# Gated linear attention into two expert layers: one Newton factor, split weights, load order

## The chip, the cores and the metric

The kernel runs on one core of a Trainium2 chip. The metric is the device time of one execution in microseconds (us), median of several runs. Engine names in the rows: PE is TensorE (PEld its weight loads), DVE is VectorE, ACT is ScalarE, POOL is GpSimd, SP is SyncE; a "q" behind a name is that engine's sequencer or DMA queue.

## What is computed

```python
for t in range(S):                                   # q, k, v, alpha: 4 x 8 heads x 768 x 48
    state = alpha[:, :, t, :, None] * state + einsum('bhd,bhe->bhde', k[:, :, t], v[:, :, t])
    y[:, :, t] = einsum('bhd,bhde->bhe', q[:, :, t], state)
x = y as 3072 tokens x 384
h = x @ w_in                                         # 384 x 2048
P = a[0] + a[1]*h + a[2]*h**2 + a[3]*h**3
Q = 1 + |b[0]|*|h| + |b[1]|*h**2
x2 = (P / (Q + 1e-6)) @ w_out                        # 2048 x 384
h = x2 @ w_in2
out = (h * tanh(log(1 + exp(h)))) @ w_out2
```

## The kernel before, in words

**Attention.** The sequence is cut in 24 steps of 128 tokens (`STEPS`; six per batch element), all eight heads at once, in pairs of heads on 112 partitions. For step c VectorE multiplies up the decays (`scan`, L643), ScalarE makes an estimate of their inverse as exp(-ln d) (`inverse_decay`, L476 and L478), and VectorE makes it exact with a Newton step: `newton_a` (L660) is d times the estimate, `newton_b` (L665) is (that - 2) times the estimate, `decayed_q` (L671) multiplies with -q. `decayed_k` (L652) is k times the decay. TensorE transposes k (`transpose_k`, L319), makes `scores` (L331), the new state (`new_state`, L342, L346) and the output (`y_begin` L359 from the old state, `y_end` L373 from the masked scores). VectorE masks the scores (`mask`, L681), scales the state (`decayed_state`, L693), and `x_high`, `x_low` (L495, L700) part the output into a rounded and a remaining piece, which six small DMAs (`lay_x`, L229) lay into X, the input of the first layer.

**Layers.** Tokens go in 6 tiles of 512, the 2048 hidden features in 16 blocks, so 96 blocks n per layer (n = 0 to 95 the first, 96 to 191 the second). Each fp32 product is made of three of parts: high x high, high x low, low x high (`block_in`, L398 to L400, nine matmuls of 512 columns; `block_out`, L416 to L418, nine more, six or seven blocks later). Between them for the first layer: `rational` on ScalarE (L510, L513, L515), the product of Q's parts on GpSimd (L197, "q"), `numerator` on VectorE (L712 then L716, which reads what L712 wrote), `invert` on ScalarE (L529, L531), `correction`, `quotient`, `corrected` on VectorE (L737, L745, L755), `g_high` (ScalarE, L538), `g_low` (VectorE, L760). The second layer has `mish` (L520), `clamp`, `n_of_e`, `weighted` (L721, L726, L731), and its `quotient` in L749.

**Order.** Every engine's program is written by hand and runs in order. Five steps (0 to 4) run ahead of the first block; then each group of four blocks n to n+3 carries step c = 4 + n/4 of the attention, up to n = 76 ("a base" n). `block_in(n)` has two PSUM banks in turn there and waits for the numerator of block n-2. GpSimd's waits in L184 to L196 hold its product q(n) until VectorE has ended a named operation.

**Weights.** A chunk f (128 x 768: the parts of w_in and w_out for one block) is split into WH (rounded, ScalarE L499) and WL (the rest). For the first layer ScalarE writes -WH into WL (L502) and GpSimd's queue adds the chunk to it once more from memory (`add_raw`, L178, an accumulating DMA); nine chunks ahead of the loop, seven at the points of `SPLITS1`. For the second layer the chunk is loaded into LOW, which lies on WL, and VectorE subtracts (`w_low`, L705), at the points of `SPLITS2`. SyncE's queue issues all other loads in order, among them `load_alpha`, `load_kq`, `load_v`, `load_w` and `lay_x` (L207, L216, L224, L234, L229); each waits there for what it needs.

## Time and profile before

| | us |
|---|---|
| median of 3 runs | 972.81 (972.76 to 974.23) |
| the profiled execution | 971.28 |
| its span | 969.5 |

The profile is of one execution. Busy times of TensorE come from overlapping, pipelined matmuls. In the timeline a row is a run of like instructions: start, length, engine, line, operation, output and inputs, count, and in brackets the engine's idle time ahead of it with what ended it. Where one VectorE instruction follows another without a wait, its start lies 0.08 us ahead of the end of the one before.

### The profile page before, as it was taken

The page shows a single profiled execution, that of the slowest core. Times are in us where ns is not written, and L with a number is a line of the kernel's source. Part 1 is how long each engine was busy: PE and PEld are TensorE (multiplying, and loading weights), DVE is VectorE, ACT ScalarE, POOL GpSimd, SP SyncE. Part 2 cuts the span into 40 slices and gives each one's busy share as a digit, 9 for nine tenths or more (in the row PEclk, how much of TensorE's full clock was granted, in tenths as well). Part 3 has the DMA queues.
Part 4 walks back from the last instruction along what each step waited for, and adds up shares of the span by engine and source line. Part 5 has one row for each costly group of instructions (what it writes and reads, how often), then busy time and mean ns, then how long its engine had stood idle before and what let it go on. Part 6 is the DMA issues. An engine that isn't in the chain of part 4 may idle for free.

```text
span 969.5 us, 14077 instructions
## 1 busy us (share of the span) xinstructions
PE 911.5 (94%) x5126; PEld 739.7 (76%) x5126; DVE 878.6 (91%) x1027; ACT 666.4 (69%) x836; POOL 140.6 (14%) x123
## 2 busy tenths in 40 slices
PE   7557999999999999999999988899999999999997
PEld 7435778877778778878878766788888888888885
DVE  6549999999999999999888999999999999999995
ACT  3739987887877887787897775565555555655552
POOL 0212332222222222222223200000000000000000
PEclk9869999999999999999999999999999999999999
DMA  9984442223322223320214320010010010000000
GB/s 277 258 211 96 86 102 55 53 68 83 96 54 53 86 55 84 73 79 17 82 39 141 98 82 1 33 59 6 1 66 1 1 66 0 33 1 1 34 1 32
DMA packets 41588, 64.62 MB, mean 67 GB/s; under 512 B 4656, under 2 KB 26160, under 8 KB 41520
## 3 DMA queue, kind: packets, MB, share of 16 engines
q1 hardware_dynamic: 38640, 55.86, 20.3%
q0 software_dynamic: 2304, 6.29, 3.6%
q10 hardware_dynamic: 576, 1.57, 0.5%
q8 instruction: 41, 0.67, 0.3%
q14 instruction: 27, 0.22, 0.1%
HBM read 44.83 MB, written 9.44 MB: 56 GB/s over the span
## 4 chain that ended last, share of the span: by engine, by line
PE 51%; DVE 25%; issue 6%; ACT 6%; DMA 6%; SPq 4%; POOL 2%; DVEq 0%; POOLq 0%; ACTq 0%
PE PS L398 8%; PE PS L399 8%; PE PS L400 8%; PE PS L416 8%; PE PS L417 8%; PE PS L418 8%; DVE T L755 4%; DMA LD<-akq 4%; DVE T L745 4%; DVE T L737 3%; POOL T L197 2%; DVE GL L760 2%; SPq L229 2%; DVE T L712 2%; DVE SM L681 1%
## 5 line engine op out<-in xcount | busy, mean ns | idle before, releaser
L398 PE MATMUL PS<-X,WH 128*128 128x512 f32 x576 | 231.7, 402 | 11.3 <-DVE WL L705 7.3
L416 PE MATMUL PS<-GH,WH 128*128 128x512 f32 x576 | 225.3, 391 | 6.2 <-DVE GL L760 4.1
L399 PE MATMUL PS<-X,WH 128*128 128x512 f32 x576 | 225.4, 391 | 0.0
L400 PE MATMUL PS<-X,WL 128*128 128x512 f32 x576 | 225.4, 391 | 0.0
L417 PE MATMUL PS<-GL,WH 128*128 128x512 f32 x576 | 224.4, 390 | 0.0
L418 PE MATMUL PS<-GH,WL 128*128 128x512 f32 x576 | 224.4, 390 | 0.0
L538 ACT ACTIVATE GH<-T 128x1024 fp32r<-128x1024 f32 x96 | 101.7, 1059 | 136.0 <-DVE T L755 133.1
L197 POOL TENSOR_TENSOR T<-T 128x512 f32<-128x512 f32 x96 | 125.5, 1310 | 374.1 <-DVE T L745 126.7
L398 PEld LDWEIGHTS PS<-X,WH 128*128 128x128 f32 x576 | 108.6, 189 | 41.3 <-DVE WL L705 9.5
L416 PEld LDWEIGHTS PS<-GH,WH 128*128 128x128 f32 x576 | 108.4, 188 | 31.5 <-DVE GL L760 6.2
L529 ACT ACTIVATE T<-T,CA 128x1024 f32<-128x1024 f32 x96 | 110.4, 1150 | 30.6 <-POOL T L197 27.6
L400 PEld LDWEIGHTS PS<-X,WL 128*128 128x128 f32 x576 | 108.6, 188 | 23.3
L418 PEld LDWEIGHTS PS<-GH,WL 128*128 128x128 f32 x576 | 108.3, 188 | 22.7
L417 PEld LDWEIGHTS PS<-GL,WH 128*128 128x128 f32 x576 | 108.4, 188 | 22.3
L737 DVE SCALAR_TENSOR_TENSOR T<-T 128x1024 f32<-128x1024 f32 x96 | 116.8, 1217 | 8.5 <-ACT T L531 8.5
L399 PEld LDWEIGHTS PS<-X,WH 128*128 128x128 f32 x576 | 108.7, 189 | 20.6
L760 DVE TENSOR_TENSOR GL<-T,GH 128x1024 fp32r<-128x1024 f32 x96 | 117.0, 1218 | 5.9 <-ACT GH L538 5.9
L755 DVE SCALAR_TENSOR_TENSOR T<-T 128x1024 f32<-128x1024 f32 x96 | 117.2, 1221 | 0.4
L531 ACT ACTIVATE T<-T 128x1024 f32<-128x1024 f32 x96 | 102.0, 1062 | 3.1
L520 ACT ACTIVATE T<-PS 128x512 f32<-128x512 f32 x96 | 55.9, 588 | 64.4 <-PE PS L400 64.4
L716 DVE SCALAR_TENSOR_TENSOR T<-T,CA,PS 128x512 f32<-128x512 f32 x96 | 71.7, 747 | 10.3
L513 ACT ACTIVATE T<-T,CA 128x512 f32<-128x512 f32 x96 | 78.5, 817 | 3.2
(70 smaller groups left out, 1002.6 us busy)
## 6 DMA issues: line engine op xcount, KB each, us to landing
LD<-akq SPq DMA_DIRECT2D x20, 448.0 KB, 4.2
WL<-w POOLq DMA_DIRECT2D x16, 384.0 KB, 8.4
LOW<-w SPq DMA_DIRECT2D x16, 384.0 KB, 3.0
X<-XA SPq DMA_DIRECT2D x42, 144.0 KB, 2.7
RAW<-w SPq DMA_DIRECT2D x12, 384.0 KB, 13.2
x<-XO SPq DMA_DIRECT2D x6, 768.0 KB, 3.7
QK<-x SPq DMA_DIRECT2D x6, 768.0 KB, 4.5
y<-XO SPq DMA_DIRECT2D x6, 768.0 KB, 3.6
```

The lines of the kernel that those rows point to most:

```text
L197: e.tensor_tensor(t2, t2, t1, ALU.mult).then_inc(S["q_made"], 1)
L398: e.matmul(h, WH[:, f, wk], XH[:, b, k, :], start=k == 0, stop=False)
L399: e.matmul(h, WH[:, f, wk], XL[:, b, k, :], start=False, stop=False)
L400: last = e.matmul(h, WL[:, f, wk], XH[:, b, k, :], start=False, stop=k == KT - 1)
L416: e.matmul(bank[j], WH[:, f, wj], GH[:, b, :], start=start, stop=False)
L417: e.matmul(bank[j], WH[:, f, wj], GL[:, b, :], start=False, stop=False)
L418: last = e.matmul(bank[j], WL[:, f, wj], GH[:, b, :], start=False, stop=stop)
L529: e.activation(t1, t2, ACT.Ln, bias=ONE_EPS if n < BLOCKS else TWO).then_inc(S["logged"], 1)
L531: e.activation(t1, t1, ACT.Exp, scale=-1.0).then_inc(S["inverted"], 1)
L737: e.scalar_tensor_tensor(t2, t2, 1.0 + RATIONAL_EPS if n < BLOCKS else 2.0, t1, ALU.add, ALU.mult).then_inc(S["t_made"], 1)
L755: e.scalar_tensor_tensor(t4, t2, 2.0, t4, ALU.subtract, ALU.mult).then_inc(S["g_made"], 1)
L760: e.tensor_tensor(gl, work(n)[3], gh.bitcast(F32), ALU.subtract).then_inc(S["g_low"], 1)
```

## The change

Of the attention: GpSimd multiplies q in place by the estimate of the inverse decay (`scale_q`). VectorE's `near_one` is minus decay times estimate, and `decayed_q` is (near_one + 2) times the scaled q, so one VectorE operation a step falls away. For step c + 2 of a base `scale_q` stands in GpSimd's order between q(n+1) and q(n+2), and waits for `g_low(n-2)`.

Of the first layer: `numerator` becomes `cubic` and `quadratic`, with other VectorE work between them; the two masks stand there, too. `y_end(c)` moves behind `block_in(n)` and `block_out(n-6)`.

Of the first weights: chunks 0 to 5 are not read twice. TensorE makes chunk minus WH in PSUM (identity times the chunk plus minus identity times WH) and ScalarE copies it to WL (`w1_low`). Chunks 6 to 15 keep the accumulating DMA, split at `SPLITS1` 3, 4 and 3 at a time. SyncE's loads are in a new order; ScalarE's queue no longer loads chunks 0 to 3, but issues the last three DMAs of `lay_x(3)`.

Of the second weights: chunks 0 to 4 keep `w_low`, chunks 5 to 15 get minus WH from ScalarE and the accumulating DMA from GpSimd's queue. In the second layer the split stands ahead of `g_high(n-2)`.

```diff
-FIRST = 9
-SPLITS1 = {0: (9, 10), 4: (11, 12), 8: (13, 14, 15)}
-SPLITS2 = {88: (0,), 90: (1,), 92: (2,), 94: (3, 4), 96: (5, 6), 98: (7,), 100: (8, 9), 102: (10,), 104: (11, 12),
-           106: (13, 14), 108: (15,)}
+BY_PE = 6
+FIRST = 6
+SPLITS1 = {0: (6, 7, 8), 4: (9, 10, 11, 12), 8: (13, 14, 15)}
+SPLITS2 = {86: (0,), 88: (1,), 90: (2,), 92: (3,), 94: (4, 5), 96: (6, 7), 98: (8, 9), 100: (10, 11), 102: (12, 13),
+           104: (14, 15)}
+BY_DVE = (0, 1, 2, 3, 4)
+BY_DMA = tuple(f for f in range(FB) if f not in BY_DVE)
...
+        def by_engine(m, f):
+
+            return f in BY_DVE if m else f < BY_PE
+
...
+        def apart(f):
+
+            return PS[:, 2:4, 0:D_MODEL] if f % 2 else PS[:, 0:2, 0:D_MODEL]
...
+            def add_raw(m, f):
+                e.wait_ge(S["w_neg"], FB - BY_PE + BY_DMA.index(f) + 1 if m else f - BY_PE + 1)
+                e.dma_start(WL[:, f, :], w[m, f], accum_op=ALU.add).then_inc(s_wl[f], 16)
...
+            def scale_q(c):
+                if 0 < c < SPT:
+                    e.wait_ge(S["scanned"], PAIRS * (c + 2))
+                elif c > SPT + 2:
+                    e.wait_ge(S["g_low"], 2 * (c - SPT - 2))
+                e.wait_ge(S["exp_decay"], c + 1)
+                e.wait_ge(s_kq[c % EARLY], 16 * (c // EARLY + 1))
+                q = arrived(c)[0:ROWS, 2, :].rearrange("p (a n) -> p a n", a=PAIRS)
+                e.tensor_tensor(q, q, QK[0:ROWS, c % 2, :, :], ALU.mult).then_inc(S["q_scaled"], 1)
+
+            for c in range(SPT + 2):
+                scale_q(c)
             for n in range(BLOCKS):
...
                 elif n % 4 == 1:
-                    e.wait_ge(S["x_low"], SPT + n // SPT + 1)
+                    e.wait_ge(S["g_made"], n // 2)
...
                 e.tensor_tensor(t2, t2, t1, ALU.mult).then_inc(S["q_made"], 1)
+                if n % SPT == 1 and SPT + n // SPT + 2 < STEPS:
+                    scale_q(SPT + n // SPT + 2)
                 for f in SPLITS1.get(n - 3, ()):
-                    add_raw(f)
+                    add_raw(0, f)
+                for f in SPLITS2.get(n - 1, ()):
+                    if f in BY_DMA:
+                        add_raw(1, f)
...
-                for to, of in x_place(c):
+                for to, of in itertools.islice(x_place(c), 3 if c == SPT - 1 else 6):
...
+            load_w(0, 0)
             load_alpha(3)
             load_v(2)
             load_kq(3)
+            load_w(0, 1)
+            load_v(3)
+            load_alpha(4)
+            load_w(0, 2)
+            load_kq(4)
+            load_w(0, 3)
             e.dma_start(CF[:, :], coef.to_broadcast([P, 6])).then_inc(S["coef"], 16)
+            load_v(4)
+            lay_x(0)
             load_w(0, 4)
-            load_alpha(4)
-            load_v(3)
-            load_kq(4)
             load_alpha(5)
+            load_kq(5)
+            lay_x(1)
             load_w(0, 5)
+            lay_x(2)
+            lay_x(3)
+            load_alpha(6)
             load_w(0, 6)
...
-            for f in range(11, FB):
+            for f in range(8, FB):
                 load_w(0, f)
...
+            def split_w(f):
+                e.wait_ge(S["w_high"], f + 1)
+                e.wait_ge(S["neg_ident"], 1)
+                if f >= 2:
+                    e.wait_ge(S["w1_low"], f - 1)
+                for half in range(2):
+                    to, of = apart(f)[:, half, :], slice(half * D_MODEL, (half + 1) * D_MODEL)
+                    e.matmul(to, IDENT[:, :], LOW[:, f, of], start=True, stop=False)
+                    m = e.matmul(to, MINUS[:, :], WH[:, f, of], start=False, stop=True)
+                m.then_inc(S["w_apart"], 1)
...
                 if m == 0:
-                    e.wait_ge(s_wl[f], 16)
+                    if f < BY_PE:
+                        e.wait_ge(S["w1_low"], BY_PE)
+                    else:
+                        e.wait_ge(s_wl[f], 16)
...
-                    e.wait_ge(S["w_low"], f + 1)
+                    if f in BY_DVE:
+                        e.wait_ge(S["w_low"], BY_DVE.index(f) + 1)
+                    else:
+                        e.wait_ge(s_wl[f], 16 if f < BY_PE else 32)
...
+                if c == 0:
                     keep_warm(4)
+                for f in ((), (0,), (1,), (2, 3), (4, 5))[c]:
+                    split_w(f)
             for n in range(0, BLOCKS, SPT):
                 c = SPT + n // SPT
                 if c < STEPS:
                     new_state(c)
-                    y_end(c)
                 block_in(n)
                 if n >= 6:
                     block_out(n - 6)
+                if c < STEPS:
+                    y_end(c)
...
-            for f in range(4):
-                e.dma_start(RAW[:, f, :], w[0, f]).then_inc(s_w[f], 16)
...
+            e.wait_ge(S["x_low"], SPT)
+            for to, of in itertools.islice(x_place(SPT - 1), 3, 6):
+                e.dma_start(to.bitcast(F32), of.bitcast(F32)).then_inc(S["x_laid"], 16)
+            w_high(0, 4)
+            w1_low(2)
+            w1_low(3)
+            inverse_decay(5)
...
+            w_high(0, 5)
+            w1_low(4)
+            w1_low(5)
...
                     copy_out(n // FB - 1)
+                for f in SPLITS2.get(n, ()):
+                    w_high(1, f)
+                    if f in BY_DMA:
+                        w_neg(1, f)
                 g_high(n - 2)
-                for f in SPLITS2.get(n, ()):
-                    split_w(1, f)
...
-            def newton_b(c):
-                e.wait_ge(S["near_one"], c + 1)
-                e.scalar_tensor_tensor(QK[0:ROWS, c % 2, :, :], RS[0:ROWS, :, :], 2.0, QK[0:ROWS, c % 2, :, :],
-                                       ALU.subtract, ALU.mult).then_inc(S["inv_decay"], 1)
...
+                e.wait_ge(S["q_scaled"], c + 1)
                 e.scalar_tensor_tensor(
-                    QK[0:ROWS, c % 2, :, :], QK[0:ROWS, c % 2, :, :], -1.0,
-                    arrived(c)[0:ROWS, 2, :].rearrange("p (a n) -> p a n", a=PAIRS), ALU.mult,
+                    QK[0:ROWS, c % 2, :, :], RS[0:ROWS, :, :], 2.0,
+                    arrived(c)[0:ROWS, 2, :].rearrange("p (a n) -> p a n", a=PAIRS), ALU.add,
                     ALU.mult).then_inc(S["decayed_q"], 1)
...
+            def cubic(n):
+                t3 = work(n, 1)[2]
+                e.wait_ge(S["h_u"], n + 1)
+                e.tensor_tensor(t3, t3, h_bank(n), ALU.mult).then_inc(S["w_made"], 1)
...
+                cubic(n)
+                if c + 1 < STEPS:
+                    decayed_state(c + 1)
+                quadratic(n)
                 if n:
                     corrected(n - 2)
+                cubic(n + 1)
                 x_low(c)
-                numerator(n + 1)
+                quadratic(n + 1)
                 if n:
                     g_low(n - 2)
                 if c + 3 < STEPS:
                     scan(c + 3)
+                correction(n)
+                quotient(n)
+                cubic(n + 2)
                 if c + 1 < STEPS:
                     mask(c + 1, 1)
+                quadratic(n + 2)
+                corrected(n)
+                cubic(n + 3)
+                if c + 1 < STEPS:
                     mask(c + 1, 0)
-                correction(n)
-                quotient(n)
-                numerator(n + 2)
-                corrected(n)
-                numerator(n + 3)
+                quadratic(n + 3)
...
-                for f in SPLITS2.get(n - 2, ()):
-                    w_low(f)
-                numerator(n)
-                numerator(n + 1)
+                cubic(n)
+                cubic(n + 1)
+                quadratic(n)
+                quadratic(n + 1)
                 g_low(n - 2)
...
+                for f in SPLITS2.get(n - 2, ()):
+                    if f in BY_DVE:
+                        w_low(f)
```

## Rows read from the trace of the kernel before

**Rows 1.** The page, part 1: busy time, share of the span, instructions

```profile
PE 911.5 (94%) x5126; PEld 739.7 (76%) x5126; DVE 878.6 (91%) x1027; ACT 666.4 (69%) x836; POOL 140.6 (14%) x123
```

**Rows 2.** Windows: length, busy time (instructions) of each engine, clock, DMA share, GB/s

```profile
0.00:63.00 63.00, 36.40 (x442) 31.21 (x442) 34.03 (x72) 27.41 (x41) 9.13 (x20) 0.84 1.03 269
63.00:133.00 70.00, 60.23 (x380) 47.00 (x378) 59.84 (x83) 63.32 (x87) 22.25 (x20) 0.97 0.46 96
133.00:463.00 330.00, 327.30 (x2181) 262.29 (x2180) 319.24 (x432) 265.61 (x350) 81.83 (x64) 1.00 0.26 67
...
540.00:620.00 80.00, 68.57 (x285) 53.54 (x285) 77.23 (x77) 51.95 (x63) 3.81 (x3) 0.98 0.17 58
620.00:950.00 330.00, 330.00 (x1457) 273.25 (x1456) 312.49 (x288) 186.65 (x210) 0.00 (x0) 1.00 0.06 20
```

**Rows 3.** Timeline around the first product: start, length, engine, line, operation, tiles, idle

```profile
39.60 9.64 SPq L229 DMA_DIRECT2D X<-GH  x6
...
57.65 1.37 DVE L643 TENSOR_TENSOR_SCAN DEC<-LD,ONES 112x128 f32<-112x128 f32 x4 [19.71 <-DMA LD<-akq]
...
63.07 0.58 PE L398 MATMUL PS<-X,WH 128*128 128x512 f32 x1
```

**Rows 4.** DMA queues from 0 to 63: packets, MB, share of 16 engines

```profile
q1 hardware_dynamic: 7832, 11.77, 66.3%
q0 software_dynamic: 1296, 3.54, 29.0%
```

**Rows 5.** Chain that ended last, from 360 to 390: start, length, what

```profile
363.89 1.09 PE PS L331 x16
...
384.89 1.09 PE PS L331 x16
```

**Rows 6.** Timeline of `scores` for steps 2 and 3

```profile
25.34 1.16 PE L331 MATMUL PS<-QK 48*128 48x128 f32 x16
...
31.18 1.16 PE L331 MATMUL PS<-QK 48*128 48x128 f32 x16
```

**Rows 7.** Groups by line from 133 to 463: busy, mean ns, idle before

```profile
L197 POOL TENSOR_TENSOR T<-T 128x512 f32<-128x512 f32 x64 | 82.6, 1291 | 249.5 <-DVE QK L671 99.6 <-DVE T L745 98.4 <-DVE XA L700 30.4
...
L665 DVE SCALAR_TENSOR_TENSOR QK<-RS,QK 112x512 f32<-112x512 f32 x15 | 10.2, 683 | 0.0
```

**Rows 8.** Timeline of the ramp: `scan(7)`, a split, transpose 6, the wait at n = 8

```profile
71.52 1.36 DVE L643 TENSOR_TENSOR_SCAN DEC<-LD,ONES 112x128 f32<-112x128 f32 x4
...
77.35 0.83 ACT L499 ACTIVATE WH<-RAW 128x768 fp32r<-128x768 f32 x1
...
78.96 0.83 ACT L499 ACTIVATE WH<-RAW 128x768 fp32r<-128x768 f32 x1
...
84.13 1.01 PE L319 MATMUL PS<-IDENT,QK 112*128 112x112 f32 x4 [3.91 <-DVE QK L652]
...
125.83 1.23 DVE L760 TENSOR_TENSOR GL<-T,GH 128x1024 fp32r<-128x1024 f32 x1 [1.70 <-ACT GH L538]
```

**Rows 9.** The page, part 6: DMA issues, KB each, us to landing

```profile
LD<-akq SPq DMA_DIRECT2D x20, 448.0 KB, 4.2
WL<-w POOLq DMA_DIRECT2D x16, 384.0 KB, 8.4
```

**Rows 10.** Timeline of VectorE: the two products with h

```profile
383.80 0.68 DVE L712 TENSOR_TENSOR T<-T,PS 128x512 f32<-128x512 f32 x1
384.59 0.75 DVE L716 SCALAR_TENSOR_TENSOR T<-T,CA,PS 128x512 f32<-128x512 f32 x1
```

**Rows 11.** Timeline: `w_low`, and the GpSimd products that start beside it

```profile
528.03 0.95 DVE L705 TENSOR_TENSOR WL<-LOW,WH 128x768 fp32r<-128x768 f32 x1
...
528.26 3.13 POOL L197 TENSOR_TENSOR T<-T 128x512 f32<-128x512 f32 x2 [6.14 <-DVE T L755]
```

**Rows 12.** Groups by line from 540 to 620: `w_low`

```profile
L705 DVE TENSOR_TENSOR WL<-LOW,WH 128x768 fp32r<-128x768 f32 x14 | 12.9, 950 | 0.0
```

**Rows 13.** Timeline of ScalarE: `g_high` in the change of weights

```profile
567.45 1.06 ACT L538 ACTIVATE GH<-T 128x1024 fp32r<-128x1024 f32 x1 [3.64 <-DVE T L755]
```

More of the change, by code:

```diff
@@ L1 @@
+import itertools
 from contextlib import ExitStack
@@ L42 @@
 ones one_dec ident0 ident mask consts
-neg_a abs_b decayed_kt near_one inv_decay decayed_q scanned decayed_state masked0 masked1 x_low x_laid
-ln_decay exp_decay k_copied x_high w_high w_neg w_low
+neg_a abs_b decayed_kt near_one q_scaled decayed_q scanned decayed_state masked0 masked1 x_low x_laid
+ln_decay exp_decay k_copied x_high w_high w_neg w_low neg_ident w_apart w1_low
 k_turned scored state_made y_begun y_made hidden summed
@@ L409, in block_out @@
                     e.wait_ge(S["p_made"], BLOCKS)
-                elif f == 0 and m == 0 and i:
+                elif n == 0:
+                    e.wait_ge(S["w1_low"], BY_PE)
+                elif f == 0 and m == 0:
                     e.wait_ge(S["x2_out"], i)
@@ L495, in x_high, with w_high, w1_low, w_neg @@
                 e.activation(outputs(c)[0:ROWS, :, 0, :], Y4[0:ROWS, :, :], ACT.Copy).then_inc(S["x_high"], 1)
-            def split_w(m, f):
+            def w_high(m, f):
                 e.wait_ge(s_w[f], 16 * (m + 1))
-                e.activation(WH[:, f, :], (LOW if m else RAW)[:, f, :], ACT.Copy).then_inc(S["w_high"], 1)
-                if not m:
-                    e.wait_ge(S["w_high"], f + 1)
-                    e.activation(WL[:, f, :], WH[:, f, :].bitcast(F32), ACT.Copy, scale=-1.0).then_inc(S["w_neg"], 1)
+                e.activation(WH[:, f, :], (LOW if by_engine(m, f) else RAW)[:, f, :], ACT.Copy).then_inc(S["w_high"], 1)
+            def w1_low(f):
+                e.wait_ge(S["w_apart"], f + 1)
+                e.activation(WL[:, f, :].rearrange("p (a n) -> p a n", a=2), apart(f), ACT.Copy).then_inc(S["w1_low"], 1)
+            def w_neg(m, f):
+                e.wait_ge(S["w_high"], m * FB + f + 1)
+                e.activation(WL[:, f, :], WH[:, f, :].bitcast(F32), ACT.Copy, scale=-1.0).then_inc(S["w_neg"], 1)
             def rational(n):
@@ L567, in scalar_program @@
             copy_kt(0)
-            for c in range(SPT):
-                inverse_decay(c + 2)
-                x_high(c)
-                copy_kt(c + 1)
-                if c:
-                    split_w(0, 2 * c - 1)
-                split_w(0, 2 * c)
-                if c == 2:
-                    e.wait_ge(S["coef"], 16)
-                    e.activation(CA[:, 6:8], CF[:, 4:6], ACT.Abs).then_inc(S["abs_b"], 1)
-            split_w(0, 7)
-            split_w(0, 8)
+            inverse_decay(2)
+            x_high(0)
+            copy_kt(1)
+            w_high(0, 0)
+            inverse_decay(3)
+            x_high(1)
+            copy_kt(2)
+            w_high(0, 1)
+            inverse_decay(4)
+            w1_low(0)
+            x_high(2)
+            copy_kt(3)
+            w_high(0, 2)
+            w_high(0, 3)
+            w1_low(1)
+            x_high(3)
+            copy_kt(4)
+            e.wait_ge(S["x_low"], SPT)
[5 more added lines that the diff above has]
+            inverse_decay(5)
+            e.wait_ge(S["coef"], 16)
+            e.activation(CA[:, 6:8], CF[:, 4:6], ACT.Abs).then_inc(S["abs_b"], 1)
+            w_high(0, 5)
+            w1_low(4)
+            w1_low(5)
+            for f in range(BY_PE, FIRST):
+                w_high(0, f)
+                w_neg(0, f)
             for n in range(0, FREE, SPT):
@@ L599, in scalar_program @@
                 for f in SPLITS1.get(n, ()):
-                    split_w(0, f)
+                    w_high(0, f)
+                    w_neg(0, f)
             g_high(FREE - 4)
@@ L620, in scalar_program @@
                     copy_out(n // FB - 1)
+                for f in SPLITS2.get(n, ()):
+                    w_high(1, f)
+                    if f in BY_DMA:
+                        w_neg(1, f)
                 g_high(n - 2)
-                for f in SPLITS2.get(n, ()):
-                    split_w(1, f)
                 if n == BLOCKS + 8:
@@ L769, in vector_program @@
             decayed_k(0)
-            newton_a(0)
-            newton_b(0)
+            near_one(0)
             decayed_q(0)
-            for c in range(SPT + 1):
+            for c in range(SPT - 1):
                 scan(c + 2)
@@ L835, in vector_program @@
             for f in SPLITS2[BLOCKS - 2]:
-                w_low(f)
+                if f in BY_DVE:
+                    w_low(f)
             for n in range(BLOCKS, 2 * BLOCKS, 2):
@@ L847, in vector_program @@
                 for f in SPLITS2.get(n, ()):
-                    w_low(f)
+                    if f in BY_DVE:
+                        w_low(f)
                 quotient(n)
```

82 lines of the change are left out of this document (36 added, 46 removed).

## The prediction

> **What bounds the kernel now.** I read the page's busy shares first, then the window table by stage, then the chain and the timeline where the table shows TensorE idle. The page says TensorE 94%, VectorE 91% [rows 1]: two engines near full, so an average decides nothing. The table by stage [rows 2] parts the span in five. From 0 to 63 us TensorE has 36.4 us of small work, warming matmuls among it, and the DMA engines are full (share 1.03). From 63 to 133 it has 60.2 of 70, while ScalarE is busy 63.3. From 133 to 463 it has 327.3 of 330, VectorE 319.2 beside it. From 540 to 620 it has only 68.6 of 80, and VectorE 77.2. From 620 on it is never idle: 1457 matmuls in 330 us are 0.2265 us each, and that part can't move. So there are three places with time in them: the 63 us ahead of the first product, the ramp behind it, and the change of weights at 540 to 620.
>
> The start is a DMA matter. SyncE's queue needed 9.64 us to issue the six stores of one `lay_x`, and alpha of step 6, issued behind them, let `scan(6)` begin only at 57.65, after 19.71 us of idle VectorE; the first product follows at 63.07 [rows 3]. In these 63 us the plain queue moved 11.77 MB in 66.3% of the time of 16 engines, 41.8 us, so 282 GB/s. The nine accumulating transfers moved 3.54 MB in 29.0%, 18.3 us: 194 GB/s [rows 4].
>
> In the middle the chain runs on TensorE from one `scores` to the next, 363.89 to 384.89, 21.00 us [rows 5]. VectorE needs almost the same (319.2 of 330), but it is the follower.
>
> **The start.** Counted from the shapes, a step's alpha, k, q are 0.688 MB, v 0.197, a weight chunk 0.393, one `lay_x` 0.393. Removed: the accumulating second read of the first nine chunks, 18.3 us of DMA time [rows 4], and four chunks that ScalarE's queue sent ahead of the step data. Moved: chunks 6 to 15 now stand behind `load_alpha(6)`. What must land for alpha 6 is 4.13 (steps 0 to 5) + 0.98 (v 0 to 4) + 2.36 (six chunks) + 1.57 (four lays) + 0.23 = 9.3 MB, at 282 GB/s 33 us. The steps themselves ran every 5.84 us (`scores` at 25.34 and 31.18 [rows 6]); without the removed product (0.68, starts 0.60 apart [rows 7]) that is 5.2, and x_low(3) comes at some 31 instead of 37. `scan(5)` then ends at 33, alpha 6 lands 4 us later, and from `scan(6)` to the first product it was 5.4 us with `y_end` between, at half clock [rows 3]; now 4 to 5.4: first product at 41 to 43. The price on the other side: split_w needs w_high(5), two matmuls per half and `w1_low(5)`. From x_low(3) on, ScalarE has three DMA issues (under a full queue 9.64 / 6 = 1.6 each, I take 0.6), two w_high and four w1_low (0.83 each, as the copy of the same width in [rows 8]) and two decay activations (1.3): about 8.5 us, so 39.5. Both paths end together; I take 42.
>
> It doesn't stay at 21 us of gain. In the new order alpha 7, k/q 6 and v 6 stand behind ten chunks: 3.93 + 0.20 + 0.46 + 0.20 + 0.23 = 5.0 MB, 17.8 us behind a queue that restarts at 33 to 35. Alpha 7 lands at 53 to 55. `scan(7)` stands in VectorE's order after quadratic(1) and ahead of correction(0), 8.5 us behind the first product: it could run at 50.5 and waits to 54. Before it ran at 71.52 [rows 8], so 17.5 us are left, and here that wait is what comes last. GpSimd's new product for step 6 stands ahead of q(2) and q(3) and of `add_raw(6..8)`: it waits for k/q 6 at about 52.5, is over at 54, and q(2) is wanted at 56: free.
>
> **The ramp.** ScalarE limits it now: transpose 6 waited 3.91 us at 84.13 for VectorE, which waited for `g_high` behind the two splits of n = 0; the three splits of n = 8 cost 1.70 us at 125.83 in the same way. One split is 1.61 us (starts 77.35 and 78.96) [rows 8]. The change makes the splits 3, 4, 3 instead of 2, 2, 3. At n = 0 the wait for alpha 7 hides them, and the 1.4 us that `g_low(0)` waited is gained. At n = 4 they add 3.2 us to a full ScalarE; the lighter VectorE gives back about half. Chunk 6 is added at about 61 and lands 5 to 8.4 us later [rows 9]; block 6 wants it at 67: at most 2 us late, inside the wait at n = 4. Net for start and ramp: 17.5 + 1.4 + 0.7 - 1.6 = 18 us. Bounds: 12 (transfers at the whole window's 269 GB/s, half clock in the first products as in the 0.84 of [rows 2], all 3.2 us paid) and 23 (no wait for alpha 7).
>
> **The middle.** VectorE loses `newton_b`, 0.60 us a step. The two products with h now have another instruction between them: 383.80 to 384.59 is 0.79 against 0.60 for neighbours that don't depend on each other [rows 10], so 0.19 x 4 = 0.76. Its step falls from some 20.8 (319.2 / 330 x 21.0 = 20.3 busy, and the gaps in these pairs, which count as idle) to 19.4. TensorE's step of 21.00 keeps its instructions; `y_end` only moves behind one pair of blocks. I follow that on ScalarE: x_high(c) waits for it, so rational(n) starts about 3.7 us later (y_end's place minus one block's end), rational(n+3) still starts when block n+3 ends, and quadratic(n) comes 1.5 us ahead of block n+2. So this gain is hidden by TensorE, and only its 2.7 us of idle can go: 1 us, between 0 and 2.5.
>
> The GpSimd product is not in the trace. Its nearest row is the 128x512 product, 1291 ns [rows 7]; I take 1.3 us. It needs k/q of step c+2, which lands 4.2 us after issue [rows 9]; the wait for `g_low(n-2)` ends some 5.7 us after the issue, by the seven VectorE operations between. Bounds of its effect on VectorE: nothing, or 1.3 us of a waiting scan per step, 19.4 + 1.3 = 20.7, still under 21.00. The rows show such a wait: `w_low` started at 528.03 for 0.95 us, and the two GpSimd products behind it took 3.13 instead of 2 x 1.29 [rows 11]: 0.55 more, about the rest of `w_low`. The Trainium skill (SBUF — State Buffer, section Who interferes with whom) states the rule that speaks against this change: a VectorE instruction with two SBUF inputs and a GpSimd instruction that reads SBUF exclude each other, and the later one waits for the whole of the first. By that rule the scan beside the new product pays up to 1.3 us; without it, nothing. By that rule, the trace agrees.
>
> **The change of weights.** From 540 to 620 VectorE runs 14 `w_low` of 950 ns, 12.9 us [rows 12]. Eleven of the sixteen go away. TensorE's idle there is 80 - 68.6 = 11.4 us, plus some 1.6 at half clock (0.98 granted). Without them VectorE has 64.3 us of work in 80, and two blocks in and out (36 matmuls, 8.16 us) outlast its share. `w_low` no longer meets GpSimd's products either (0.55 x 3). In exchange ScalarE gets eleven negations of 0.84, GpSimd eleven accumulating issues. The splits move ahead of `g_high`, where ScalarE sat idle for 3.64 us [rows 13]; a pair of splits is 3.2: it fits. Landing is 8.4 us at the median [rows 9] under a full queue; a chunk is split six blocks ahead, 24 us, of which 15 or more are left after ScalarE. What is late next is `invert` behind `g_high`, perhaps 0.25 us in five couples. I take 12 of the 13 us; bounds 6 (half of the chunks late) and 15.
>
> **Sum.** The profiled execution took 971.3 us (span 969.5), 1.5 under the median of 972.8. 971.3 - 18 - 1 - 12 = 940.3; against the median 941.8, say 942.
>
> **The rivals.** *The bulk of weights bites harder*: k/q 6 and alpha 7 land at 60 instead of 54, GpSimd stands with q(2) and q(3) behind it, and clock and ScalarE lose 3 more. For it: the queue held SyncE for 9.64 us in one `lay_x`. Against: no accumulating transfers until then. 951. *The accumulating chunks of the second weights are late*: the wait of blocks 99 and on for `w_low` comes back as one on the DMA; gain there 3 instead of 12: 951. *The two engines in each other's way*: the scan waits 1.3 us for the new product, and `g_low` 0.55 for the old ones, as in [rows 11]. VectorE's step is then 19.4 + 1.3 + 0.55 = 21.25 and with the wait it lays on ScalarE behind it up to 21.4, against 21.00: 0.4 us in 20 steps, 8 us: 950. The rule of the Trainium skill named above is this rival's. *Slower than before*: GpSimd works in order, and q(n+2) stands behind the product that waits for k/q of step c+2. Up to a landing of 9 us nothing happens (5.7 + 3.4 until q(n+2) is wanted); from there each us is paid in each of 20 steps. It turns the sign from 31 / 20 = 1.6 us a step, a landing of 10.6 us; with 12 us it gives 942 + 3 x 20 = 1002. Against it: 4.2 us measured [rows 9] and DMA shares of 0.26 [rows 2]. *The change does not do what it says*, the GpSimd product taking twice as long: 2.6 us still ends before q(n+2): inside the forecast.
>
> **Chances.** Forecast 0.70, bulk 0.12, late chunks 0.08, port 0.07, slower 0.03. Range: 971.3 + 1.5 - 23 - 2.5 - 15 = 932 at the low end; 955 at the high end, the sum of the small bounds (12 + 0 + 6 = 18). 0.2%, 2 us, is what a measurement of this kernel can tell from none: faster 0.96, same 0.01, slower 0.03.
>
> **What would show it.** First product at 41 to 43, and VectorE waiting for LD<-akq at about 50 for some 3.5 us, next to a GpSimd wait at the same transfer. `scores` at 21.00 us in the middle with VectorE idle 1 to 1.5 us a step. No wait on `w_low` behind 540, TensorE idle there under 3 us, the last 330 us as before. Wrong would be: scores further apart than 21.1, a wait of block 100 and later on WL<-w, or GpSimd's product above 2 us.

## The result, and the profile after

The changed kernel takes 951.57 us (median of 4 runs, 949.03 to 952.24) against 973.52 (972.76 to 974.49) for the kernel before, run beside it: a ratio of 0.977, 95% interval 0.975 to 0.979. It is 22 us faster. The forecast was 942, the range 932 to 955. So sign and range held, and 9.6 us of the forecast are missing. The profiled execution took 952.24 us with a span of 950.5; it is the longest of the four, so the two spans differ by 19.0 us where the medians differ by 22.0. The stages below are taken from the spans, and by them 12 us of the forecast are missing.

TensorE is busy for more time than before although the kernel is shorter: 924.0 against 911.5 us [rows 1]. Page, part 1, of the kernel after, and part 6 for the accumulating transfers, which landed in 5.9 us at the median instead of 8.4 [rows 9]:

```profile
PE 924.0 (97%) x5138; PEld 746.1 (78%) x5138; DVE 866.9 (91%) x992; ACT 673.0 (71%) x848; POOL 175.3 (18%) x152
...
WL<-w POOLq DMA_DIRECT2D x21, 384.0 KB, 5.9
```

Windows by stage (columns as in [rows 2]). The borders are the kernel's own now: first product at 45, step 8 of the attention at 121, step 23 at 442.

```profile
0.00:45.00 45.00, 41.84 (x430) 33.75 (x432) 31.63 (x63) 22.36 (x36) 8.87 (x17) 1.00 0.93 242
45.00:121.00 76.00, 65.05 (x410) 50.32 (x406) 61.38 (x85) 68.03 (x93) 29.54 (x26) 0.93 0.60 139
121.00:442.00 321.00, 317.68 (x2083) 251.53 (x2084) 305.25 (x400) 251.76 (x335) 97.81 (x75) 0.99 0.25 67
...
520.00:600.00 80.00, 79.18 (x348) 64.82 (x347) 75.39 (x75) 69.68 (x87) 17.19 (x17) 1.00 0.54 128
600.00:930.00 330.00, 330.00 (x1457) 273.34 (x1457) 316.55 (x292) 189.87 (x214) 0.00 (x0) 1.00 0.06 20
```

The last row is as before to the instruction: 1457 matmuls in 330 us. The row above it is the clearest gain: TensorE has 79.2 of 80 us in the change of weights, before 68.6. The start lost its idle TensorE, too: 41.8 of 45 against 36.4 of 63.

To place the 19.0 us of span I use four marks in the timeline: the first product, `scores` of step 8, `scores` of step 23, and the end.

| us in the span | first product | scores, step 8 | scores, step 23 | end |
|---|---|---|---|---|
| before | 63.07 | 133.3 | 447.8 | 969.5 |
| after | 45.30 | 121.1 | 441.9 | 950.5 |

So start and ramp gave 12.2 (forecast 18), the middle **cost** 6.3 (320.8 against 314.5; forecast: 1 gained), and what lies behind gave 13.1 (forecast 12). Two of the three terms were off, 5.8 and 7.3 us, and the third was right in size.

**The middle.** Chain of the kernel after: one step is 21.32 us, not 21.00 [rows 5].

```profile
377.99 1.09 PE PS L366 x16
...
399.31 1.09 PE PS L366 x16
```

Timeline of VectorE and GpSimd at the end of such a step, with the new product (L203) beside the scan:

```profile
402.99 2.42 DVE L731 TENSOR_TENSOR_SCAN DEC<-LD,ONES 112x128 f32<-112x128 f32 x4
403.16 1.35 POOL L203 TENSOR_TENSOR LD<-LD,QK 112x512 f32<-112x512 f32 x1 [1.64 <-DVE GL L845]
405.34 1.19 DVE L822 SCALAR_TENSOR_TENSOR T<-T 128x1024 f32<-128x1024 f32 x1
```

The four scans take 2.42 us; before they took 1.36 (the `scan` row of [rows 8], 57.65 in [rows 3]). The product waits for `g_low` and so starts 0.17 us behind the scan. The wait that [rows 11] showed for `w_low` is here. Timeline of the change in a step with a copy of x2_out on ScalarE (L607): the long scan there ends in a wait of TensorE for a mask.

```profile
333.56 1.44 ACT L607 ACTIVATE XO<-PS 128x1536 f32<-128x1536 f32 x1
...
338.31 2.42 DVE L731 TENSOR_TENSOR_SCAN DEC<-LD,ONES 112x128 f32<-112x128 f32 x4
...
344.39 0.56 PE L381 MATMUL PS<-V,KN 128*48 128x48 f32 x16 [1.63 <-DVE SM L764]
```

**The start.** Timeline of TensorE ahead of the first product: `scores` (L366), and the two matmuls of `split_w` (L419, L420) with their halves.

```profile
24.17 1.16 PE L366 MATMUL PS<-QK 48*128 48x128 f32 x16
...
28.49 0.82 PE L419 MATMUL PS<-LOW,IDENT 128*128 128x384 f32 x2
28.85 0.63 PE L420 MATMUL PS<-WH,MINUS 128*128 128x384 f32 x1
...
30.24 1.16 PE L366 MATMUL PS<-QK 48*128 48x128 f32 x16
...
37.94 1.16 PE L366 MATMUL PS<-QK 48*128 48x128 f32 x16
```

From 28.49 to 30.24 a chunk holds TensorE for 1.75 us. The steps are 6.1 and 7.7 us apart, not 5.2. They would be further apart still, but behind step 0 the kernel after leaves out the warming matmuls, which took 1.02 us of each step before. Timeline of the kernel before, the warming matmuls and the end of x_low(3), then that end in the kernel after:

```profile
30.16 1.07 PE L312 MATMUL PS<-ONES,IDENT 128*128 128x128 f32 x8
...
36.38 0.69 DVE L700 TENSOR_TENSOR GL<-PS,GL 112x512 fp32r<-112x512 f32 x1 [0.20 <-ACT GL L495]
...
34.86 0.69 DVE L783 TENSOR_TENSOR GL<-PS,GL 112x512 fp32r<-112x512 f32 x1 [1.53 <-ACT GL L553]
```

x_low(3) ends at 35.55, 1.5 us earlier than before and 4.5 later than forecast. Timeline of VectorE in the kernel after, its three waits for others on the way:

```profile
41.22 2.41 DVE L731 TENSOR_TENSOR_SCAN DEC<-LD,ONES 112x128 f32<-112x128 f32 x4 [3.45 <-DMA LD<-akq]
...
51.34 0.69 DVE L794 TENSOR_TENSOR T<-T,PS 128x512 f32<-128x512 f32 x1 [4.73 <-ACT T L578]
...
56.27 1.46 DVE L731 TENSOR_TENSOR_SCAN DEC<-LD,ONES 112x128 f32<-112x128 f32 x4 [0.62 <-DMA LD<-akq]
```

Alpha 6 lands at 41.2 where I had 37. The wait for alpha 7, my 3.5 us, is 0.62. The transfer wasn't early: it lands at about 56.2 where I had 53 to 55. VectorE came to it late, at 55.65 instead of 50.5, and the wait before it is one for ScalarE.

### The profile page after: what moved, and what is told of

Same layout as the page of the kernel before. It is cut to its first block, busy times and chain, and to the rows that moved or that the text cites. A ratio compares the mean times of both kernels' runs of the same rounds, so it can differ in the third digit from the quotient of the medians.

```text
span 950.5 us, 14138 instructions
## 1 busy us (share of the span) xinstructions
PE 924.0 (97%) x5138; PEld 746.1 (78%) x5138; DVE 866.9 (91%) x992; ACT 673.0 (71%) x848; POOL 175.3 (18%) x152
## 4 chain that ended last, share of the span: by engine, by line
PE 75%; ACT 8%; DVE 8%; issue 6%; POOL 1%; ACTq 0%; DVEq 0%; POOLq 0%
PE PS L450 12%; PE PS L451 11%; PE PS L452 11%; PE PS L470 11%; PE PS L471 11%; PE PS L472 11%; PE PS L408 2%; PE PS L366 2%; ACT T L578 2%; PE PS L394 1%; DVE T L830 1%; DVE T L840 1%; ACT T L573 1%; PE PS L347 1%; ACT WH L557 1%
## 5 line engine op out<-in xcount | busy, mean ns | idle before, releaser
L845 DVE TENSOR_TENSOR GL<-T,GH 128x1024 fp32r<-128x1024 f32 x96 | 117.3, 1222 | 13.1 <-ACT GH L601 13.0
L794 DVE TENSOR_TENSOR T<-T,PS 128x512 f32<-128x512 f32 x96 | 65.0, 680 | 20.4 <-ACT T L578 20.4
```

What stands on the lines that cost most here:

```text
L845: e.tensor_tensor(gl, work(n)[3], gh.bitcast(F32), ALU.subtract).then_inc(S["g_low"], 1)
```

## The experiments

Four explanations were on the table for the two missing terms. **A**: moving `y_end` costs TensorE 0.32 us a step by itself. **B**: the new product stops the scan, and the steps that have least room (those with the copy of x2_out, 1.44 us more on ScalarE) pay for it: 22.11, 22.10 and 23.38 us against 21.03, 21.03 and 21.33 before. **C**: `split_w` on TensorE sets the start. **D**: the loads set it, with ScalarE (**G**) limiting the ramp behind. For the gain at the change of weights: the **hybrid** (11 `w_low` gone), the earlier points of the splits (**E**: block 86 to 104 instead of 88 to 108), or their place ahead of `g_high` (**F**). All runs have the kernel before beside them, whose medians were 973.39, 973.40 and 974.45.

### Undoing moves in the changed kernel

**e1_masks_yend_back** puts `y_end` back ahead of `block_in(n)`, and both masks back ahead of `correction(n)`.

```diff
                     new_state(c)
+                    y_end(c)
                 block_in(n)
                 if n >= 6:
                     block_out(n - 6)
-                if c < STEPS:
-                    y_end(c)
...
+                if c + 1 < STEPS:
+                    mask(c + 1, 1)
+                    mask(c + 1, 0)
                 correction(n)
...
```

> The changed kernel with y_end(c) back ahead of block_in(n) and both masks back ahead of correction(n); cubic and quadratic stay apart. Theory A (the middle lost 6 us because the move of y_end starts one more group of small matmuls among the large ones, and because the late masks hold up new_state): scores come every 21.00 us again instead of 21.32, no wait of 1.6 us for a mask, 945 to 946 us. Rival B (the middle lost them to GpSimd's new product, which stops the scan for 1.1 us a step): the spacing stays at 21.3, 951 us or more, since VectorE gets the two gaps of 0.19 back.

Measured 947.76 us, ratio 0.974 (0.972 to 0.977), 4 less than the change. Chain of this kernel:

```profile
375.11 1.09 PE PS L366 x16
...
396.11 1.09 PE PS L366 x16
```

21.00 again: A holds for the step. The steps with x2_out stay long (21.89, 21.91, 22.52), the scan stays at 654 ns a piece: B isn't touched by this. The time is 2 us over what I expected, since the middle fell by 3.2 only (to 317.6) where 15 x 0.32 is 4.8. The starts of `scores` show where the rest went: nine steps lost 0.26 to 0.32 us and the third with x2_out 0.87, but the two steps from 184.3 to 226.0 grew to 20.89 and 20.78 us, from 20.45 and 20.40.

**e2_yend_back** puts only `y_end` back and leaves the masks late.

> The changed kernel with y_end(c) alone back ahead of block_in(n); the masks stay late. Theory A: the small matmuls cost 0.32 us less a step, but y_end now waits for the second mask, which ends some 1.3 us after TensorE gets there; spacing between 21.0 and 22.3 us, 946 to 966, most likely 958. Rival B: y_end's place makes no difference, 951 us.

Measured 981.74 us, ratio 1.009 (1.006 to 1.011): slower than the kernel before, a miss of over 20 us. Waits of TensorE in it, 133 to 450 (us in total, times, longest):

```profile
PE PS L408 <- DVE SM L763: 21.3, 14, 2.3
```

`y_end` (L408) needs the masked scores, and the changed order makes these later. Fourteen waits of 1.5 us stall a full TensorE. The two moves belong together: the change put the masks behind other work and had to put `y_end` behind the blocks for that. That is how the 0.32 came into the change.

**e10_before_yend_late** is the other side: the kernel before, with `y_end` moved and nothing else.

```diff
                     new_state(c)
-                    y_end(c)
                 block_in(n)
                 if n >= 6:
                     block_out(n - 6)
+                if c < STEPS:
+                    y_end(c)
```

> The kernel before with one part alone: y_end(c) behind block_in(n) and block_out(n-6). Theory A: TensorE's step becomes 21.32 instead of 21.00, 4.8 us over the 15 steps from score 8 to score 23 and some 6 in all, 978 to 980. Rival (the small matmuls cost the same wherever they stand, the 0.32 came from something else in the change): 973.

Measured 980.85 us, ratio 1.007 (1.005 to 1.009): 6.4 us for a move that adds no instruction; the step is 21.32 us, the middle 320.1 instead of 314.5. A is shown, in both kernels. In the timelines one sees where the time sits. Before, `new_state` and `y_end` (L373) are one run of small matmuls, and the transpose (L319) stands alone between blocks:

```profile
374.63 0.56 PE L346 MATMUL PS<-V,KN 128*48 128x48 f32 x16
375.02 1.05 PE L373 MATMUL PS<-SM,V 128*48 128x128 f32 x16
376.00 0.50 PE L398 MATMUL PS<-X,WH 128*128 128x512 f32 x1
...
379.99 0.39 PE L418 MATMUL PS<-GH,WL 128*128 128x512 f32 x1
380.21 0.55 PE L319 MATMUL PS<-IDENT,QK 112*128 112x112 f32 x4
```

After, `y_end` (L408) stands between the blocks and the transpose (L354):

```profile
388.73 0.56 PE L381 MATMUL PS<-V,KN 128*48 128x48 f32 x16
389.22 0.50 PE L450 MATMUL PS<-X,WH 128*128 128x512 f32 x1
...
393.25 0.39 PE L472 MATMUL PS<-GH,WL 128*128 128x512 f32 x1
393.57 1.08 PE L408 MATMUL PS<-SM,V 128*48 128x128 f32 x16
394.58 0.60 PE L354 MATMUL PS<-IDENT,QK 112*128 112x112 f32 x4
394.95 0.48 PE L450 MATMUL PS<-X,WH 128*128 128x512 f32 x1
```

The instructions are the same, and so is the number of changes between small and large matmuls, as `y_end` leaves one small run and joins another. What changed are its neighbours, counted from start to start: from `new_state` to what follows 0.49 us instead of 0.39, from the last matmul of a block to the small run 0.32 instead of 0.22, and the other 0.12 in three places (`y_end` itself 1.01 instead of 0.98, transpose to block 0.37 instead of 0.32, the first matmuls of the block behind `new_state`). The price is shown; why these neighbours cost more is not.

### The product beside the scan

**e3_tiny_scale** leaves all but one column of `scale_q`'s product out (the rest of q stays unscaled), so that GpSimd's instruction is there but short.

```diff
+                q, g = q[:, :, 0:1], QK[0:ROWS, c % 2, :, 0:1]
-                e.tensor_tensor(q, q, QK[0:ROWS, c % 2, :, :], ALU.mult).then_inc(S["q_scaled"], 1)
+                e.tensor_tensor(q, q, g, ALU.mult).then_inc(S["q_scaled"], 1)
```

> The changed kernel with GpSimd's new product on one column of 128 in each block, so q is left unscaled in the others: part of the computation is left out. The scan beside it should take 1.37 us instead of 2.4. Theory A (hidden under TensorE): spacing stays 21.32, 949 to 951.5 us; only the three steps in which ScalarE also copies x2_out can gain up to 1 us each. Rival B (the port is what costs): 945 or less, spacing towards 21.0.

Measured 947.59 us, ratio 0.973 (0.970 to 0.976): 4 less than the change, between the two expectations. Groups from 133 to 440, the scan and the product:

```profile
L732 DVE TENSOR_TENSOR_SCAN DEC<-LD,ONES 112x128 f32<-112x128 f32 x52 | 17.7, 404 | 0.0
...
L204 POOL TENSOR_TENSOR LD<-LD,QK 112x4 f32<-112x4 f32 x14 | 3.6, 257 | 28.4 <-DVE GL L846 28.4
```

The scan is back at 404 ns from 666 in the change. The plain step stays at 21.32 (that is A's part), but the steps with x2_out fall to 21.32, 21.32 and 20.70, and the middle to 316.2: 4.6 us are B's, 4.3 of them in those three steps. In plain steps of this kernel VectorE has room for the 1.1 us, in those three it has not. The first product still comes at 45.24 us, although the scan behind alpha 6 is short there too (1.37 us instead of 2.41): the chain then runs over ScalarE's last rounding of weights (w_high(5)) and `split_w(5)`, which end at almost the same time as that scan's masks do in the change.

**e6_product_alone** is the kernel before with the new product: `newton_b` falls away from VectorE, `scale_q` comes to GpSimd, where the first six stand between the nine accumulating transfers ahead of the loop.

```diff
+            def scale_q(c):
...
+                e.tensor_tensor(q, q, QK[0:ROWS, c % 2, :, :], ALU.mult).then_inc(S["q_scaled"], 1)
...
-                    newton_b(c + 1)
```

> The kernel before with one part of the change alone: q times the estimate by GpSimd, near_one and the shorter decayed_q on VectorE, newton_b gone. Theory A (hidden under TensorE's 21.00 us a step, the start set by the loads): 970 to 974, scores 21.00 us apart. Rival (VectorE was the bound of the middle): 0.6 us a step in 20 steps and the start, 958 to 961.

Measured 981.5 us, ratio 1.008 (1.006 to 1.009): 8 us **slower** than the kernel before, with one VectorE operation less per step. Groups from 133 to 460:

```profile
L657 DVE TENSOR_TENSOR_SCAN DEC<-LD,ONES 112x128 f32<-112x128 f32 x56 | 33.2, 653 | 1.5 <-DMA LD<-akq 1.5
```

The middle is 321.0 us, 6.5 more than before, and here the steps with x2_out hold 2.7 of them only (21.92, 21.91 and 22.28 us): most of the plain steps are longer, too. A likely reason, not tested, is that this kernel's VectorE lacks the time that the change gained by parting `cubic` and `quadratic`.

**e11_product_by_masks** is e6 with another place for the product: it waits until the scan that stands in the same base is over and so runs beside the masks.

```diff
-                elif c > SPT + 2:
+                elif SPT + 2 < c < STEPS - 1:
+                    e.wait_ge(S["scanned"], PAIRS * (c + 2))
+                elif c > SPT + 2:
                     e.wait_ge(S["g_low"], 2 * (c - SPT - 2))
```

> The kernel before with the product for q on GpSimd alone, as in the run that was 8 us slower than before, but the product held until the next scan is over, so that it runs beside the masks. Port theory: the scan falls from a mean of 653 ns to 404, VectorE's step loses 0.6 us instead of gaining 0.4, and the middle is TensorE's 21.00 a step: 970 to 974, no slower than before. Rival (the 8 us are the wait of decayed_q or of q(n+2) for the product): 978 to 982.

Measured 972.86 us, ratio 0.999 (0.998 to 1.000), 8.6 us less than e6 by one changed wait. The scan:

```profile
L659 DVE TENSOR_TENSOR_SCAN DEC<-LD,ONES 112x128 f32<-112x128 f32 x56 | 19.1, 405 | 1.5 <-DMA LD<-akq 1.5
```

The middle is 313.4, 1.1 less than before and 7.6 less than in e6; the first product comes 1.9 us earlier, too, which the wait doesn't touch. So B is shown, and with it the other half of the forecast for the middle: an operation taken off VectorE gives 1 us where TensorE sets the step. It was the price of the new instruction that I had set at nothing.

**e8_scale_by_masks** puts both repairs into the change: e1's order and e11's wait.

> The changed kernel with y_end and both masks back in their places, and GpSimd's new product held until scan(c+1) is over, so that it runs beside the two masks, which read one operand from PSUM. Theory A with the port as its second part: the scan takes 1.37 us instead of 2.4, the steps with a copy of x2_out lose nothing (21.0 instead of 21.9, 21.9 and 22.5 us), 943 to 945 us against 947.8 without the move of the product. Rival (the port cost nothing, those steps are ScalarE's): 947 to 948.

Measured 944.64 us (941.40 to 945.43), ratio 0.970 (0.968 to 0.972): 7 us below the change, the best of all versions. Timeline of VectorE and GpSimd:

```profile
396.90 1.23 DVE L846 TENSOR_TENSOR GL<-T,GH 128x1024 fp32r<-128x1024 f32 x1 [0.19 <-ACT GH L602]
398.04 1.36 DVE L732 TENSOR_TENSOR_SCAN DEC<-LD,ONES 112x128 f32<-112x128 f32 x4
399.32 1.26 DVE L765 TENSOR_TENSOR SM<-PS,MASK 128x512 f32<-128x512 f32 x2
399.48 1.30 POOL L205 TENSOR_TENSOR LD<-LD,QK 112x512 f32<-112x512 f32 x1 [3.97 <-DVE DEC L732]
400.50 1.37 DVE L823 SCALAR_TENSOR_TENSOR T<-T 128x1024 f32<-128x1024 f32 x1
```

The same 1.30 us product, now beside two masks, which read one input from PSUM: they take 1.26 together, the product isn't stretched, and the instruction behind them, which reads SBUF twice, takes 0.18 us more (1.37 against 1.19), beside the product's last piece. The middle is 313.1, about the 320.8 of the change less 4.6 for B (e3) and 3.2 for A (e1). The whole kernel gained less than the middle's 7.7, because `scores` of step 8 come at 123.4, 2.3 us later than in the change.

### The start

**e5_three_by_dve** makes chunks 3 to 5 of the first weights with `w_low` on VectorE instead of `split_w`, one of them behind `scan(6)` and ahead of the masks.

```diff
...
             scan(SPT + 1)
+            w_low(3, 0)
+            w_low(4, 0)
             scan(SPT + 2)
+            w_low(5, 0)
```

> The changed kernel with chunks 3, 4 and 5 of the first weights split by VectorE (w_low, 0.87 us each, in its idle time before alpha 6 arrives) instead of by TensorE's four matmuls each. Theory C (split_w, 1.74 us a chunk on a TensorE that is 100% busy from 20 to 40 us, sets the start): the 7.71 us between scores 3 and 4 fall to 6.0, the first product comes at 42 to 43.5 instead of 45.3, and the kernel gains 1.5 to 3 us, 948.5 to 950. Rival D (the loads set the start): first product at 45 as now, 951.5.

Measured 954.06 us, ratio 0.981 (0.979 to 0.984), 2.5 more than the change. The profiled execution is the longest of the four (958.78 us, the others 953.07 to 954.08). In it steps 3 and 4 move together, 6.24 us apart instead of 7.70, as C has it. But the first product comes at 47.12, later than 45.30. Waits from 30 to 60:

```profile
PE PS L377 <- DVE SM L762: 6.9, 1, 6.9
```

TensorE stands 6.9 us for a mask that now stands behind a `w_low`, so the placing spoiled this test of C.

**e9_three_by_dve_2** takes e8 and puts two of the three `w_low` behind the masks.

```diff
...
+            w_low(3, 0)
             scan(SPT + 2)
             mask(SPT, 1)
             mask(SPT, 0)
+            w_low(4, 0)
+            w_low(5, 0)
```

> The kernel with y_end, masks and the new product in their best places (944.6 us), and chunks 3 to 5 of the first weights by VectorE again, but now two of them behind the masks of step 4, so that the masks no longer wait for chunk 5. Theory C: scores 4 at 36.5 as in the run with the three ahead of the masks, first product at 43 to 44.5 instead of 46.3, 942 to 943.5. Rival D (alpha 6, and with it the order of the loads, sets the start): first product within 0.5 of 46.3, 944.6. Rival G (ScalarE, whose copies of weights run 49 to 84 us without a pause, limits the ramp): first product earlier, but the scores of step 8 within 1 us of 123.4 and the time the same.

Measured 946.12 us, ratio 0.971 (0.969 to 0.973), against 944.64 without it: no gain. Timeline of VectorE:

```profile
39.87 2.39 DVE L730 TENSOR_TENSOR_SCAN DEC<-LD,ONES 112x128 f32<-112x128 f32 x4 [2.30 <-DMA LD<-akq]
```

The scan behind alpha 6 begins 0.97 us earlier than in e8 (40.84), but that isn't `split_w`: the `scores` of step 0 are already 1.19 us earlier in this execution (11.94 against 13.13). The first product is at 46.32 as in e8 (46.27). Timeline of TensorE from `new_state` on and windows from 43 to 46 (columns as in [rows 2]), first e8, then e9:

```profile
44.44 0.53 PE L379 MATMUL PS<-DC,IDENT 48*48 48x192 f32 x4
...
46.27 0.50 PE L452 MATMUL PS<-X,WH 128*128 128x512 f32 x1
...
43.00:46.00 3.00, 3.00 (x40) 2.01 (x40) 2.19 (x4) 1.05 (x2) 0.28 (x1) 1.00 0.97 364
...
42.99 0.88 PE L379 MATMUL PS<-DC,IDENT 48*48 48x192 f32 x4 [5.39 <-DVE SM L763]
...
44.48 1.91 PE L410 MATMUL PS<-SM,T 128*48 128x128 f32 x16
46.32 0.55 PE L453 MATMUL PS<-X,WH 128*128 128x512 f32 x1
...
43.00:46.00 3.00, 3.00 (x36) 2.37 (x36) 3.00 (x5) 0.00 (x0) 0.00 (x0) 0.50 1.04 408
```

`new_state` starts 1.45 us earlier in e9, but without `split_w` TensorE has stood still for 5.39 us ahead of it, and the granted clock is 0.50, the lower of its two levels (1.2 GHz), where e8 has 1.00. The same small matmuls take 3.33 us to the first product instead of 1.83. So `split_w` also kept the clock up, and taking it away cost 1.50 us; besides, the scan takes 2.39 us in e9 and 1.37 in e8. C is therefore neither shown nor refuted: e9 took the work off TensorE, and with it came these two losses. What ends last is spread: alpha 6 stands behind `lay_x(3)` in SyncE's queue, and behind its scan come whatever makes the last chunks and then ScalarE. Which of these alone is worth how much was not settled; no run changed the order of the loads.

### The change of weights

**e4_all_w_low** is the change with `w_low` for all sixteen chunks of the second weights.

```diff
-BY_DVE = (0, 1, 2, 3, 4)
+BY_DVE = tuple(range(16))
```

> The changed kernel with all 16 chunks of the second weights split by VectorE's w_low, as before, at the new points. Theory A (the eleven w_low taken off VectorE are the gain at the change of weights): 10 to 13 us slower than the changed kernel, 961 to 965, TensorE waiting for WL<-w_low again. Rival B (the gain came from the new points and from w_low no longer standing ahead of the products with h): at most 4 us slower, 955 or less.

Measured 957.97 us, ratio 0.984 (0.981 to 0.987): 6.4 us more than the change, where I expected 10 to 13. With the new points, the hybrid is worth half of the term; no run has it with the old points.

**e7_w_low_old_points** is e4 with the old `SPLITS2`, from 88 to 108.

> The changed kernel with all 16 second chunks by w_low and the split points of before (88 to 108 instead of 86 to 104). Of the 13 us gained behind the last scores the 16 w_low at the new points took back 6.4. Theory E (the other 7 us are the earlier points, so that the work is spread where VectorE waits anyway): 5 to 7 us slower than with the new points, 963 to 965. Rival F (they are the place of w_low behind g_low and of the splits ahead of g_high, which this kernel keeps): 958, as with the new points.

Measured 965.16 us, ratio 0.992 (0.990 to 0.993): 7.2 more than e4, by the points alone. Waits of TensorE from 500 to 640, first e7:

```profile
PE PS L450 <- DVE WL L788: 8.6, 5, 4.0
```

then e4:

```profile
PE PS L450 <- DVE T L816: 3.9, 3, 2.4
```

With the old points a block waits for the low half of its weights itself; with the new ones that wait is gone, and only VectorE's load is left as a wait for its other results (L816). Behind step 23 e7 has 521.8 us to the end, the kernel before 521.7: the new place ahead of `g_high` (F), which e7 has, and the lighter VectorE in the first layer bring nothing visible here, with the old points. e4 has 514.7, the change 508.6.

**e12_before_new_points** is the kernel before with the new points only.

```diff
-SPLITS2 = {88: (0,), 90: (1,), 92: (2,), 94: (3, 4), 96: (5, 6), 98: (7,), 100: (8, 9), 102: (10,), 104: (11, 12),
-           106: (13, 14), 108: (15,)}
+SPLITS2 = {86: (0,), 88: (1,), 90: (2,), 92: (3,), 94: (4, 5), 96: (6, 7), 98: (8, 9), 100: (10, 11), 102: (12, 13),
+           104: (14, 15)}
```

> The kernel before with the new split points of the second weights alone (86 to 104 instead of 88 to 108), all 16 by w_low. Theory E: 5 to 7 us faster than before, 966 to 968, as these points gave 7 us inside the changed kernel. Rival F (they only help once w_low stands behind g_low): within 2 us of before.

Measured 969.47 us, ratio 0.995 (0.993 to 0.997): 5 us from three lines of numbers, somewhat less than the 7.2 in the changed kernel. TensorE's wait for `w_low` (L705), 7.3 us in four pieces before, is gone, and one of 2.5 us for `weighted` (L731) has come. In the profiled executions the stretch behind step 23 fell by 3.2 us only, from 521.7 to 518.5. e4, which has the same points and all 16 `w_low` but the places of the change, has 514.7 there. So with the new points the new places (F, perhaps with `cubic` and `quadratic` apart) seem to be worth up to 3.8 us, though with the old ones they gave nothing; this was not tested by itself.

## Why the forecast was right and where it failed

**The middle, forecast -1, measured +6.3: wrong.** The step that failed is "TensorE's step of 21.00 keeps its instructions; `y_end` only moves behind one pair of blocks". I followed the move on ScalarE and never priced it on TensorE, the engine that sets the step. It keeps its instructions and still costs 0.32 us a step (e10: 5.6 us of middle; in the changed kernel 3.2 by e1 and 3.0 by e8 against e3). The other part is the rival of two engines in each other's way, which I gave 0.07. Its mechanism was right, and my bound of it, 1.3 us of scan a step, was near the 1.1 measured; in plain steps of the changed kernel it stays hidden, as "still under 21.00" had it. What I missed were the three steps of ScalarE's copy of x2_out, which have no such room and pay 4.3 of the 4.6 us (e3); the rival had 8. With both out, e8's middle is 1.4 us under before: the -1 of the forecast.

The Trainium skill (SBUF — State Buffer, section Who interferes with whom) states the rule that I weighed and then put at a small chance. The trace agrees: beside GpSimd's product the scans that read SBUF twice took 2.42 instead of 1.36, and masks with an input from PSUM kept their 1.26 us for two.

**Start and ramp, forecast -18, measured -12.2: right in mechanism, short by a third.** First product at 45.3, not 41 to 43. The term that was mis-sized is "x_low(3) comes at some 31 instead of 37". It doesn't follow from my own step of 5.2 us: four steps of 0.64 us less bring it to 34.5, not 31. It came at 35.55; the last 1 us is the step itself (the steps ahead of x_low(3) were 5.0, 6.2 and 6.1 us), where I subtracted what VectorE lost and left out what `split_w` added on TensorE (1.75 us a chunk, for 1.02 of warming matmuls). From there on the path was as forecast: alpha 6 lands 5.7 us behind x_low(3) (I had 6) and the first product comes 4.1 us later (I had 4 to 5.4). That both paths end together was right, too (e3). How much of the start `split_w` holds is open, as e9 shows. The wait for alpha 7, which I let set the ramp, was 0.62 us; by the waits ScalarE set it instead, which no run tested. It is busy 68.0 of 76 us there, VectorE waits 4.73 us for it at 51.34, and TensorE in turn waits for VectorE, 2.91 us at 62.05 and 2.03 at 85.02. Ramp: 75.8 us between the marks where I had 73. In that stretch the granted clock was 0.93, against 0.97 before.

**The change of weights, forecast -12, measured -13.1: right in size, for half of a wrong reason.** I put the 12 us down to the eleven `w_low` that fall away. They gave 6.1 to 6.4 with the new points (e4); 7.1 to 7.2 came from splitting up to four blocks earlier (e4 against e7; chunks 4 and 6 keep their points), of which the kernel before alone gets 5.0 by the medians and 3.2 by the spans (e12). That the sum came out at 12 was luck in part. VectorE wasn't left with 64.3 us of work in 80 either, but with 75.4: I counted the old 80 us, and in the new ones TensorE ran 348 matmuls instead of 285. I had read the moved points only as a question of where ScalarE fits the splits in. The late chunks, a rival, didn't come: TensorE has no wait for a transfer there, and the transfers landed in 5.9 us.

**What the forecast said would show it**: TensorE's idle under 3 us behind 520 (0.8, right), the last 330 us unchanged (right), GpSimd's product under 2 us (1.35, right), VectorE's wait for alpha 7 at about 50 for 3.5 us (0.62 at 56, wrong), `scores` no further apart than 21.1 (21.32: the sign of a wrong step, as named).

## What to carry to other kernels

Price a moved instruction on the engine that sets the step: `y_end` cost 0.32 us a step in its new place, though neither an instruction nor a change between small and large matmuls was added. When a product goes to GpSimd, look at what VectorE does beside it and tie it by a semaphore to a stretch of instructions with an operand in PSUM; here one changed wait was worth 8.6 us (e6 against e11). Work taken off an engine that doesn't set the step gives next to nothing (e11), and work taken off TensorE can cost its clock (e9). When a buffer must be ready late in a stage, try to start filling it earlier before making the filling cheaper (e12).

## What I had not expected of the hardware

- Moving the sixteen small matmuls of `y_end` from behind `new_state` to between a block and the transpose costs 0.32 us a step: 21.00 to 21.32 in two kernels.
- A chunk of fp32 weights split by two identities, six matmul records of 128x384, holds TensorE 1.75 us.
- Only one scan of the four is stretched, to about 1.46 us; the other three keep 0.40: the scan that starts while GpSimd's product runs waits for nearly all of it.
- The same product costs the kernel before 8 us beside the scan and nothing beside the masks.
- After 5.39 us in which TensorE stood still, its next small matmuls ran at a granted clock of 0.50 and took 3.33 us instead of 1.83 (e9 against e8).
